# Keeping an attention output transposed: half sums on GpSimd, and a multiplication by transposed inverse denominators

## The edit

The output of a group never goes back to rows. ScalarE copies bank 7 in two 64-row pieces, into `o_main` and `o_cross`, so that both heads of a pair stand below one another; GpSimd adds the two arrays, [128 x 384], twice a round. VectorE computes the reciprocal of three denominators for each group, now written 64 times each, into a [128 x 384] array, and TensorE transposes 128 x 128 pieces of it (`INVERSE_AT`) into the unused last 128 columns of a ring bank that holds weights at that step. VectorE multiplies each piece, out of PSUM, by the sum of GpSimd and writes `xT`. The ring uses `out` and `xT` are gone, those of `prep`, `bits` and `bucket` have moved, and a step that begins a new group makes its score tile ahead of its product with `v`. At the end of the attention the last pair's pieces are done with whole banks.

```diff
--- before.py
+++ after.py
@@ -122,23 +122,21 @@
         in_bucket = sb(a_only, "in_bucket", [P, S], F32R)
         v_split = [sb(a_only, f"v_split{h}", [P, ST, 2 * D], F32R) for h in range(2)]
         vn = [sb(a_only, f"vn{h}", [P, ST, D]) for h in range(2)]
-        oT = sb(a_only, "oT", [P, 2, HALF])
-        o_sum = sb(a_only, "o_sum", [P, HT, D])
-        o_parts = sb(a_only, "o_parts", [P, HT, 2 * D])
-        xn = sb(a_only, "xn", [P, ST, P])
+        o_main = sb(a_only, "o_main", [P, 2, HALF])
+        o_cross = sb(a_only, "o_cross", [P, 2, HALF])
         proj_split = sb(a_only, "proj_split", [P, 2, 2, P], F32R)
         proj_in = sb(a_only, "proj_in", [P, NB])
...
+        inv_denom = raw[:, 1, 2 * BANK - S:2 * BANK].rearrange("p (c t n) -> p c t n", c=2, t=HT)
         gx_flat = gx[:].rearrange("p b n -> p (b n)")
         out_of_bucket = gx_flat[:, 0:S]
...
@@ -262,7 +257,7 @@
         G_AT = 4
         FIRST_UT_BANK = (0, 1, 7, 6)
         UT_BANK = (6, 5, 6, 5)
-        TAIL_BANK = (5, 7, 6)
+        TAIL_BANK = (5, 6)
 
         def mix_index(j, kind, d):
 
@@ -290,9 +285,11 @@
 
 
 
-        EXTRA = {-8: ("out", -3), -4: ("prep", 0), -3: ("prep", 1), -2: ("out", -2), -1: ("prep", 2), 0: ("prep", 3),
-                 2: ("bits", 0), 3: ("bits", 1), 4: ("out", -1), 5: ("xT", 0), 6: ("bucket", 0), 7: ("bucket", 1),
-                 8: ("bucket", 2), 9: ("xT", 1), 10: ("out", 0)}
+        EXTRA = {-5: ("prep", 0), -3: ("prep", 1), -1: ("prep", 2), 1: ("prep", 3), 3: ("bits", 0), 5: ("bits", 1),
+                 7: ("bucket", 0), 8: ("bucket", 1), 10: ("bucket", 2)}
+
+
+        INVERSE_AT = {0: (0, 0), 1: (0, 1), 2: (0, 2), 4: (1, 0), 5: (1, 1), 6: (1, 2)}
 
 
         BUCKET_COLS = [[(0, 0, BANK)], [(0, BANK, S), (1, 0, S - BANK)], [(1, S - BANK, S)]]
...
+        def parts_of_x(pair, c, t):
+
+            return 1 + 6 * pair + 3 * c + t + 1
+
+        def released(p, kind, i, first=False):
+
+            if kind == "weights" and i in INVERSE_AT and not first:
+                return x_parts, parts_of_x(p - 1, *INVERSE_AT[i])
             return {"weights": (pt_lo, NS * p + i + 1), "prep": (prep_lo, 4 * (p + 1) + i + 1),
...
+        def bank_free(p, use, first=False, last=False, end=False):
 
             k = USES.index(use) - len(RING)
...
@@ -526,28 +529,16 @@
                 nc.gpsimd.tensor_tensor(denom[:, u % 2, :], row_sum[:, HT * (u % 2):HT * (u % 2 + 1)],
                                         eps[:].to_broadcast([P, HT]), ALU.add).then_inc(den_done, 1)
 
-            def normalise(p, u, last=False):
-
-                g = 4 * p + u
-                if not (last and u >= 2):
-                    denominator(p, u + 2)
-                pool.wait_ge(on_copied, g + 1)
-                wait(pool, xn_done, g)
-                nc.gpsimd.tensor_tensor(o_sum[:], o_parts[:, :, 0:D], o_parts[:, :, D:2 * D],
-                                        ALU.add).then_inc(o_sum_done, 1)
-                pool.wait_ge(o_sum_done, g + 1)
-                pool.wait_ge(inv_done, g + 1)
-
-                wait(pool, xt_ready, 2 * p - 1 + u % 2)
-                nc.gpsimd.tensor_tensor(xn[:, HT * (u % 2):HT * (u % 2 + 1), D * (u // 2):D * (u // 2 + 1)], o_sum[:],
-                                        inv_denom[:, u % 2, :].unsqueeze(2).to_broadcast([P, HT, D]),
-                                        ALU.mult).then_inc(xn_done, 1)
+            def add_parts(p, c):
+
+                pool.wait_ge(ot_copied, 4 * p + 3 + c)
+                nc.gpsimd.tensor_tensor(o_main[:, c], o_main[:, c], o_cross[:, c], ALU.add).then_inc(x_summed, 1)
 
             def mix_block_0(d):
 
                 if d == 0:
                     pool.wait_ge(mu_done, 1)
...
@@ -576,7 +567,8 @@
                     mix_block_0(0)
                     mix_block_0(1)
                 if not first:
-                    normalise(p - 1, 3)
+                    denominator(p, 1)
+                    add_parts(p - 1, 1)
                 if last:
                     low_of_block_0(0)
                     mix_block_0(2)
...
@@ -584,15 +576,16 @@
                 if last:
                     low_of_block_0(1)
                     mix_block_0(3)
-                normalise(p, 0)
+                denominator(p, 2)
                 if last:
                     low_of_block_0(2)
                     low_of_block_0(3)
                 split_b_weights(p, n + 2)
-                normalise(p, 1)
+                denominator(p, 3)
                 if not last:
                     split_v(p + 1, 0, n + 3)
-                normalise(p, 2, last)
+                    denominator(p + 1, 0)
+                add_parts(p, 0)
 
             split_v(0, 0, const_steps[0] + 1, first=True)
             const_steps[0] += 1
...
@@ -681,13 +674,23 @@
                         last = mm(dst[:, c0:c1], qk[h][:, qs, rows], qk[h][:, ks, c0:c1], start, not start)
                 last.then_inc(s_ready, 1)
 
-            def weights_t(p, m):
+            def inverse_rows(p, c, t, dst):
+
+                if t == 0:
+                    pe.wait_ge(inv_done, 4 * p + 3 + c)
+                return nc.tensor.transpose(dst, inv_denom[:, c, t, :], ident[:])
+
+            def weights_t(p, m, first=False):
 
                 u, kt = m // 6, m % 6
                 if kt == 0:
                     pe.wait_ge(exp_done, NQ * p + HT * (u + 1))
-                transposed(ring_bank("weights", m), [
-                    prob[:, (HT * u + t) % 6, kt * P:(kt + 1) * P] for t in range(HT)]).then_inc(t_ready, 1)
+                dst = ring_bank("weights", m)
+                last = transposed(dst, [prob[:, (HT * u + t) % 6, kt * P:(kt + 1) * P] for t in range(HT)])
+                if m in INVERSE_AT and not first:
+                    c, t = INVERSE_AT[m]
+                    last = inverse_rows(p - 1, c, t, bank(dst)[:, HALF:HALF + P])
+                last.then_inc(t_ready, 1)
 
             def values(p, m):
 
@@ -701,16 +704,6 @@
                 mm(bank(OTB, HALF), v_split[h][:, kt, :], probT_hi[:, m % 4, :], kt == 0, False)
                 mm(bank(OTB, HALF), v_split[h][:, kt, :], probT_lo[:, m % 4, :], False,
                    kt == ST - 1).then_inc(av_done, 1)
-
-            def out_natural(g, slot, dst):
-
-                pe.wait_ge(ot_copied, g + 1)
-                transposed(dst, [oT[:, slot, t * P:(t + 1) * P] for t in range(HT)]).then_inc(on_ready, 1)
-
-            def x_transposed(p, c, dst):
-
-                pe.wait_ge(xn_done, 4 * p + 3 + c)
-                transposed(dst, [xn[:, HT * c + t, :] for t in range(HT)]).then_inc(xt_ready, 1)
 
             def keep_clock(n):
 
@@ -738,28 +731,27 @@
             def round_(p, first=False, last=False, end=False):
                 for m in steps(first, end):
                     u, kt = m // 6, m % 6
-                    wait(pe, *bank_free(p, ("weights", m), first, last))
-                    weights_t(p, m)
+                    wait(pe, *bank_free(p, ("weights", m), first, last, end))
+                    weights_t(p, m, first)
                     use = EXTRA.get(m)
                     if use and has(use, first, last):
                         kind, i = use
                         dst = ring_bank(*use)
-                        wait(pe, *bank_free(p, use, first, last))
+                        wait(pe, *bank_free(p, use, first, last, end))
                         if kind == "prep":
                             prep(p + 1, i, dst)
                         elif kind == "bits":
                             bit_products(p + 1, i, dst)
-                        elif kind == "bucket":
+                        else:
                             bucket_products(p + 1, i, dst)
-                        elif kind == "out":
-                            out_natural(4 * p + i, i % 2, dst)
-                        else:
-                            x_transposed(p - 1, i, dst)
-
+
+                    n = 3 * u + SCORES_AHEAD + kt // 2
+                    scored = kt % 2 == 1 and not (end and n >= 0)
+                    if scored and kt == LAG:
+                        score_tile(p, n)
                     if not (first and m < LAG):
                         values(p, m - LAG)
-                    n = 3 * u + SCORES_AHEAD + kt // 2
-                    if kt % 2 == 1 and not (end and n >= 0):
+                    if scored and kt != LAG:
                         score_tile(p, n)
 
             round_(0, first=True)
...
@@ -770,17 +762,15 @@
             for m in range(-LAG, 0):
                 values(PAIRS, m)
 
-            def tail(t):
-                if t == 0:
-                    out_natural(4 * PAIRS - 1, 1, TAIL_BANK[0])
-                elif t == 1:
-                    x_transposed(PAIRS - 1, 0, TAIL_BANK[1])
-                else:
-                    x_transposed(PAIRS - 1, 1, TAIL_BANK[2])
+            def tail(c):
+
+                for t in range(HT):
```

(87 more changed lines are left out.)

## The computation

```python
mask = q_bucket[:, :, :, None] == k_bucket[:, :, None, :]
scores = scale * np.matmul(q, k.transpose(0, 1, 3, 2))
scores = np.where(mask, scores, -1000000000.0)
scores = scores - np.max(scores, axis=-1, keepdims=True)
attn = np.exp(scores)
attn = attn / (np.sum(attn, axis=-1, keepdims=True) + 1e-09)
attn_out = np.matmul(attn, v)
...
x = attn_out.transpose(0, 2, 1, 3).reshape(B, S, H * D)
x = _moe_ref(x=x, **moe_kwargs)
return _moe2_ref(x=x, **moe2_kwargs)
```

## Where the time went without the edit

| | before |
|---|---|
| median of three runs | 760.71 us |
| the profiled execution: its own time, and its span | 763.18 us, 761.2 us |
| PE (TensorE matmul) busy in the span | 727.3 us (96%) |
| PEld (weight load) busy | 650.8 us (85%) |
| DVE (VectorE) busy | 386.4 us (51%) |
| ACT (ScalarE) busy | 340.4 us (45%) |
| POOL (GpSimd) busy | 179.2 us (24%) |
| granted TensorE clock, mean | 0.993 of full speed |

### Profiler output for the unedited kernel

How to read it: one execution, slowest core, us unless ns; L and a number is a source line. 1 busy time by engine, 2 the same in 40 slices (tenths; PEclk the granted TensorE clock), 3 DMA queues, 4 the chain that set the end, 5 groups by cost and what they waited for, 6 DMA issues and landing times.

```text
span 761.2 us, 12706 instructions
## 1 busy us (share of the span) xinstructions
PE 727.3 (96%) x4028; PEld 650.8 (85%) x4028; DVE 386.4 (51%) x687; ACT 340.4 (45%) x728; POOL 179.2 (24%) x232
## 2 busy tenths in 40 slices
PE   7589999999999999999999999999999999999998
PEld 6479888888888887988888888988899899898997
DVE  3487888888888886556364654522221131113112
ACT  1477788787878797433242344423111111112110
POOL 2152535252534578000000036426000000000000
PEclk9899999999999999999999999999999999999999
DMA  5786575665656440000001013203120020001001
GB/s 130 166 200 147 121 188 113 168 144 125 140 134 161 91 103 1 1 0 2 6 0 60 0 61 112 90 23 109 42 84 0 1 84 0 0 0 41 1 1 41
DMA packets 60143, 55.05 MB, mean 72 GB/s; under 512 B 34000, under 2 KB 48848, under 8 KB 59088
## 3 DMA queue, kind: packets, MB, share of 16 engines
q1 hardware_dynamic: 60112, 54.65, 28.8%
HBM read 23.57 MB, written 3.15 MB: 35 GB/s over the span
## 4 chain that ended last, share of the span: by engine, by line
PE 78%; issue 5%; DVE 5%; POOL 4%; SPq 4%; ACT 2%; DMA 1%; DVEq 0%; ACTq 0%; POOLq 0%
PE psum L624 71%; PE psum L640 6%; SPq L337 2%; DVE chunks L1143 2%; DVE in_bucket L1173 1%; ACT x L971 1%; POOL chunks L474 1%; DMA chunks<-gx 1%; PE psum L818 1%; DVE row_min L1184 1%; SPq L345 1%; ACT chunks L952 0%; ACT chunks L944 0%; SPq L342 0%; DVE chunks L1151 0%
## 5 line engine op out<-in xcount | busy, mean ns | idle before, releaser
L624 PE MATMUL psum<-chunks 128*128 128x512 f32 (+2 forms) x1200 | 252.7, 358 | 6.6 <-DMA chunks<-gx 4.0
L624 PEld LDWEIGHTS psum<-chunks 128*128 128x128 f32 x1200 | 212.6, 189 | 31.2 <-ACT x L971 3.4
L1143 DVE TENSOR_TENSOR chunks<-psum,chunks 128x384 fp32r<-128x384 f32 x240 | 130.6, 549 | 25.8 <-ACT chunks L944 20.4
L624 PE MATMUL psum<-uTh,chunks 128*128 128x384 f32 x512 | 141.6, 339 | 0.0
L1363 DVE SCALAR_TENSOR_TENSOR al<-psum,ah 128x384 fp32r<-128x384 f32 x64 | 35.7, 558 | 201.2 <-ACT ah L1121 201.2
L1121 ACT ACTIVATE ah<-psum 128x384 fp32r<-128x384 f32 x64 | 31.5, 492 | 221.2 <-PE psum L624 221.2
L624 PE MATMUL psum<-chunks,ah 128*128 128x512 f32 x384 | 121.9, 399 | 0.0
L640 PE MATMUL psum<-ident,x 128*128 128x128 f32 x672 | 110.5, 278 | 8.2 <-DVE chunks L1143 4.8
L624 PE MATMUL psum<-chunks,v_split 128*128 128x384 f32 x384 | 112.3, 375 | 4.2 <-ACT oT L944 2.7
L474 POOL TENSOR_TENSOR chunks<-raw,chunks 128x512 f32 (+4 forms) x48 | 67.5, 1430 | 183.0 <-ACT chunks L944 181.8
L944 ACT CAST chunks<-psum 128x384 fp32r<-128x384 f32 x192 | 92.6, 482 | 36.2 <-PE psum L640 30.7
(11 more groups left out here) (81 smaller groups left out, 583.1 us busy)
## 6 DMA issues: line engine op xcount, KB each, us to landing
chunks<-chunks SPq DMA_DIRECT2D x16, 576.0 KB, 5.0
raw<-in_moe_w_ch_dram SPq DMA_DIRECT2D x32, 256.0 KB, 2.9
chunks<-chunks SPq DMA_DIRECT2D x16, 384.0 KB, 6.2
x<-in_q_dram SPq DMA_DIRECT2D x16, 192.0 KB, 3.0
x<-in_k_dram SPq DMA_DIRECT2D x16, 192.0 KB, 3.8
vn<-in_v_dram SPq DMA_DIRECT2D x16, 192.0 KB, 3.9
chunks<-chunks SPq DMA_DIRECT2D x16, 192.0 KB, 6.4
chunks<-in_bucket SPq DMA_DIRECT2D x16, 192.0 KB, 4.8
```

The lines of the kernel that those rows point to most:

```text
L624: return nc.tensor.matmul(dst, a, b, start=start, stop=stop)
L1143: return nc.vector.tensor_tensor(dst, x, hi.bitcast(F32), ALU.subtract)
```

## Forecast, written ahead of the run

TensorE was taken to set the pace of the eight attention rounds (34.33 us each), VectorE close behind. TensorE could gain 2.1 us a round, 17 in all; half surviving, about 8 us, gave 753 us, range 744 to 771.

## On the chip

Run time went up by 0.68%.

The kernel after takes 766.27 us (765.39 to 768.16), the one before beside it 760.56 us (759.27 to 761.31): a ratio of 1.0068, 95% interval 1.0050 to 1.0087. By the ratio it is slower by 5.2 us. The profiled execution took 768.16 us, with a span of 766.4 us and a mean granted clock of 0.991.

What follows compares the result with a forecast made beforehand.

Steps and rivals of the forecast that it cites:

- the sum for VectorE: Work added on VectorE per attention round: wider reciprocals 1.6 us, multiplications out of PSUM 1.9 us, about 3.5 us together.
- At the same price: VectorE's reciprocal was priced like a subtraction, about 1.0 ns a column, since 3 columns took 167 ns and a 6-column subtraction 165.
- The rival: VectorE's reciprocal at 8 ns a column: 384 take over 3 us, four add 12 us a round, near 830 us; chance 0.12.
- 5.8 us idle: VectorE was busy 33.26 of 40 us, so idle about 5.8 us a round; the added work would take about 3.5.
- half of TensorE's gain to survive: In the eight attention rounds, about 1 us of TensorE's 2.1 us gain a round would remain, 8 us in all.
- The rest of the sum: TensorE per round: 2.6 us of transposes and ring-bank waits removed, 0.5 added; VectorE: multiplications out of PSUM add 1.9 us.

## Looking back

### Why the prediction was wrong

The forecast was 753 us, 8 us faster, within 744 to 771; it became 5.2 us slower. The time lies in the range, the direction is wrong.

**The main cause is the price of the reciprocal on VectorE.** The change has VectorE invert 192 columns (three denominators, 64 times each) for each group, 32 times in all, and one takes 1343 ns. With the inversion left at 3 columns (0.17 us) and the 64-fold writing on GpSimd, everything else of the change kept, the kernel took 748.0 us, 19.2 us less than the changed one and 14.0 us less than the one before. With the wide reciprocal added alone to the kernel before it took 788.16 us, 26.5 us more.

**The step that failed is a term of the sum for VectorE: "At the same price a 384-column reciprocal takes about 0.56 us: 4 x 0.4 = 1.6 us more" a round.** Two things in it were wrong. The width: a group writes 192 columns, not 384 (two groups fill a piece of 384), which by itself would have made the term smaller. The price: 6.25 ns a column was measured from 192 to 384 columns, against 1.04 for a subtraction. The term was 4 x (1.343 - 0.167) = 4.7 us a round in place of 1.6. Its worth in time was measured too. With 3 columns inverted and widened by a VectorE copy of 336 ns, 4 x 0.336 = 1.3 us more a round and so about the forecast's price, the kernel took 753.47 us: 12.9 us less than the changed one, and nearly all that lies between the forecast and the result.

The inference from one short instruction could not carry the price. At 6.25 ns, 3 columns are 19 ns of 167, and the 3-column reciprocal itself took between 116 ns (right behind a wide one) and 178 ns in these runs.

**The rival was named and underrated.** At an assumed 8 ns a column over 384 columns the forecast put it near 830 us and gave it 0.12. Measured were 6.25 ns over 192, so 1.34 us and not "over 3". The Trainium skill, page "VectorE: DVE Perf Modes", section "First, the fixed hardware budget", says that Reciprocal is an iterative divide with a repeat count of 8. The trace fits an operation of several passes (6.25 ns a column, 6.0 times the subtraction), though not a factor of eight. The page gives no time. The number of columns was the larger part of the error in 830: at 8 ns, 192 columns would add about 6 us a round and not 12.

**VectorE's idle time was no reserve.** The forecast said that VectorE also releases every ring bank, which was right, but still set the added work against "5.8 us idle" a round and expected half of TensorE's gain to survive. The chain through a ring bank runs TensorE, ScalarE, VectorE, and back. In the changed kernel a low part waited for a reciprocal, and TensorE stood still for 0.94 us until it was done. Widening by the VectorE copy, 10.8 us in all, cost 6.2 us over widening on GpSimd; the reciprocals' extra 37.7 us cost 19.2. Both are 0.5 to 0.6 us of time for each us of VectorE. It was so where VectorE had room, too: busy for 33.26 of 40 us in the kernel before, it got 42.9 us of added reciprocals, which cost 26.5 us and left it idle for 5.2 of 40 us. The chain that ended last held 12.5 of 22.8 us of them.

**The rest of the sum: right in size, partly by luck.** With the cheap VectorE copy the time was the forecast's, but its parts were not all foreseen. TensorE's gain was put at 17 us, half of it to survive. Of these about 8 are the transposes themselves: adding as many as the change removed on balance (96, 7.9 us of TensorE) to the kernel in which GpSimd widens cost 4.1 us, so about half of that part survived. The rest of the 17 are waits for ring banks, and no run measures them alone. The forecast left out that ScalarE now copies bank 7 twice (2 x 0.47 us) before TensorE may write it again, and that a step that begins a group now makes its score tile first: undoing this order, with GpSimd widening, cost 9.7 us. In the kernel before, with one copy, the same reordering alone gained 2.3 us. So it seems mostly to pay for a wait that the change itself would have brought: two omissions that nearly cancel.

**The mask transfers were not the cause.** In the changed kernel TensorE waits up to 1.1 us at a time for the next pair's masks, 4.8 us between 120 and 280 us, and with the narrow reciprocal it still waits 4.1. With the bits and buckets back at their old steps those waits were gone and the time was 770.22 us, not less; with the narrow reciprocal the old and new steps gave 748.34 and 748.0 us. Waits for ring banks took their place.

**Open:** with the narrow reciprocal and GpSimd's widening, bits at steps 2 and 4 and buckets at 6, 7 and 9 gave 756.54 us, while both the earlier and the later placing gave 748. No run tells why. Nor were the separate shares of the removed ring uses and of the scaling on VectorE measured. In the run with the wide reciprocal added to the kernel before, part of the 26.5 us may come by way of GpSimd, whose inverse stood behind it.

### What to carry to other kernels

Invert first and widen after: do a reciprocal on the fewest columns there are, and do the broadcast with a cheap operation on an engine with room; here that turned 5.2 us lost into 14.0 us gained. Before writing an instruction's price down from a row of a few columns, ask whether the fixed part hides the price of a column; if it does, the range must hold both. Where several engines pass banks around a short ring, don't count added work as free because the engine is idle on average. Here added work on VectorE cost 0.5 to 0.6 of its time, and on TensorE 0.3 to 0.5; other engines and rings were not tried.

### What the runs showed of the hardware

A VectorE reciprocal of fp32 from SBUF to SBUF took 178 ns for 3 columns, 1353 for 192, 2553 for 384 and 4953 for 768: 6.25 ns a column above 192. At 192 columns it made hardly a difference whether the input was contiguous or broadcast (1353 and 1343 ns). An fp32 subtraction took 359 and 559 ns for 192 and 384 columns, 1.04 a column, and an fp32 copy 259 and 359, 0.52 a column; a copy of 192 with a broadcast input, written in three pieces of 64, took 336. On ScalarE a copy of 64 x 384 out of PSUM took 472 ns, hardly less than the 481 of the whole 128 x 384 in the kernel before: halving the partitions gave next to nothing back, and the split nearly doubled the time.
